# Attention output and router logits from one TensorE product per block, and a subtraction moved from VectorE to GpSimd

**Profile.** The page is one execution under the profiler, slowest core; times in us unless marked ns, Lnnn a source line. Parts: engine busy times, 40 slices in busy tenths (PEclk is TensorE's granted clock), DMA queues, the critical chain, the costliest instruction groups (busy, mean ns, idle before and its releaser), DMA issues.

```text
span 622.8 us, 10695 instructions
## 1 busy us (share of the span) xinstructions
PE 595.1 (96%) x3210; PEld 482.4 (77%) x3211; DVE 366.7 (59%) x852; ACT 290.4 (47%) x590; POOL 102.4 (16%) x203
## 2 busy tenths in 40 slices
PE   8799999988999999999899999998999999999995
PEld 6576777766888888888788888886888888888884
DVE  7488888884644744556525611376577776775420
ACT  4488788554555645656535322443322322331321
POOL 7144343521100000002302311000200000000102
PEclk9799999999999999999999999998999999999999
DMA  8878888749667457646932211201221112100011
GB/s 240 259 231 251 250 264 272 234 160 335 196 211 267 170 190 263 220 169 202 365 157 66 89 34 35 67 1 34 102 65 38 35 34 68 34 1 0 27 42 69
DMA packets 39174, 89.51 MB, mean 144 GB/s; under 512 B 3296, under 2 KB 14688, under 8 KB 38752
## 3 DMA queue, kind: packets, MB, share of 16 engines
q0 software_dynamic: 13552, 55.09, 25.7%
q1 hardware_dynamic: 25584, 33.94, 18.5%
HBM read 71.66 MB, written 17.36 MB: 143 GB/s over the span
## 4 chain that ended last, share of the span: by engine, by line
PE 77%; DVE 9%; DMA 5%; ACT 5%; issue 3%; POOL 1%; ACTq 0%; DVEq 0%; POOLq 0%; SPq 0%
PE wide L930 19%; PE wide L711 9%; PE wide L713 9%; PE wide L712 9%; PE bank L711 7%; PE bank L713 7%; PE bank L712 7%; DVE score L1346 3%; DMA k_sb<-k_in 2%; ACT prob L1025 2%; PE wide L813 2%; PE bank L772 2%; DMA raw<-wab_in 2%; DVE wbuf L1431 1%; PE wide L750 1%
## 5 line engine op out<-in xcount | busy, mean ns | idle before, releaser
L930 PE MATMUL wide<-x_op,w_op 128*128 128x512 f32 x504 | 119.9, 393 | 2.4 <-DVE w_op L1571 2.4
L930 PEld LDWEIGHTS wide<-x_op,w_op 128*128 128x128 f32 x504 | 95.7, 190 | 22.9 <-DVE w_op L1571 2.9
L1431 DVE TENSOR_TENSOR wbuf<-raw,wbuf 128x2048 f32 (+1 forms) x36 | 80.9, 2288 | 37.1 <-ACT wbuf L1048 36.1
L1048 ACT ACTIVATE wbuf<-raw 128x2048 f32 (+1 forms) x36 | 67.0, 1907 | 19.5 <-issue 6.9
L1025 ACT ACTIVATE prob<-score,negmax 128x256 f32<-128x256 f32 x96 | 47.8, 501 | 24.4 <-DVE negmax L1346 24.4
L1167 ACT ACTIVATE prod_s<-prod 128x512 fp32r<-128x512 f32 x24 | 15.3, 637 | 92.6 <-DVE prod L1624 74.0
L711 PE MATMUL wide<-wbuf,slot_xT 128*128 (+1 forms) x128 | 51.5, 403 | 3.6 <-DVE slot_xT L1439 2.4
L711 PE MATMUL bank<-wbuf,slot_hT 128*128 (+1 forms) x128 | 51.6, 403 | 0.5 <-DVE slot_hT L1444 0.5
L1444 DVE TENSOR_TENSOR slot_hT<-wide,slot_hT 128x1024 fp32r<-128x1024 f32 x15 | 18.4, 1224 | 54.2 <-ACT slot_hT L1070 54.2
L713 PE MATMUL bank<-wbuf,slot_hT 128*128 (+1 forms) x128 | 50.1, 392 | 0.0
L713 PE MATMUL wide<-wbuf,slot_xT 128*128 (+1 forms) x128 | 50.1, 391 | 0.0
(11 more groups left out here) (230 smaller groups left out, 1247.8 us busy)
## 6 DMA issues: line engine op xcount, KB each, us to landing
raw<-w_in POOLq DMA_DIRECT2D x12, 2048.0 KB, 10.0
raw<-w_in POOLq DMA_DIRECT2D x16, 512.0 KB, 5.7
raw<-wab_in POOLq DMA_DIRECT2D x3, 2048.0 KB, 10.2
w_raw<-wab_in SPq DMA_DIRECT2D x12, 512.0 KB, 3.5
k_sb<-k_in SPq DMA_DIRECT2D x12, 448.0 KB, 6.5
slot_x<-x_sorted SPq DMA_DIRECT2D x17, 257.0 KB, 2.8
y_sorted<-slot_y SPq DMA_DIRECT2D x16, 257.0 KB, 6.6
y_sorted<-zeros SPq DMA_DIRECT2D x12, 257.0 KB, 5.3
```

The lines of the kernel that those rows point to most:

```text
L930: last = nc.tensor.matmul(bank, w[left], t[right], start=fresh and not (k or left or right), stop=done and k == 1 and left == 1, skip_grou ...
L1048: nc.scalar.activation(dst, src if len(dst.shape) == 2 else src.unsqueeze(1), ACT.Copy).then_inc(s_hi[m], 1)
L1431: last = V.tensor_tensor(low[..., o:o + PART], src if len(hi.shape) == 2 else src.unsqueeze(1), hi, ALU.subtract)
```

**Starting point.**

- time, median of 3 (lowest, highest): 620.93 us (619.0, 621.57)
- profiled execution: its time, its span: 624.45 us, 622.8 us
- busy over the span: PE 595.1 us (96%), DVE 366.7 (59%), ACT 290.4 (47%), POOL 102.4 (16%)
- 60 to 80 us (attention), busy of 20 us: PE 18.95, DVE 17.43, ACT 16.84, POOL 7.44; DMA share 0.90; clock 1.00
- 80 to 100 us (attention), busy of 20 us: PE 19.12, DVE 16.67, ACT 16.31, POOL 7.91; DMA share 0.89; clock 1.00
- 180 to 200 us (expert slots), busy of 20 us: PE 20.00, DVE 10.19, ACT 9.23, POOL 1.65

**Task.**

```python
# attention: 8 heads, a token sees n_global=8 first tokens and n_local=96 behind it
a = softmax(scale * q @ k.T - slope[h] * dist, where kept)
x = (a / (sum(a) + 1e-9)) @ v                      # 1536 tokens x 512
# router and experts (top 1)
logits = x @ w_gate                                # 512 x 8
e_idx = argmax(logits); gate_w = softmax(logits)[e_idx]
eom = sigmoid(x @ w_output_gate)                   # 512 x 8
out[mask] = gate_w * eom[:, e] * (relu(x[mask] @ w1[e]) @ w2[e])
# last layer
return ((out @ w_a) * (out @ w_b)) @ w_out
```

**Patch.**

`wg` holds, for each pair of heads, the identity's 128 columns beside the 32 gate columns. One product per block of `oT` with these 160 columns gives x and the logits side by side, in PSUM areas of 256 columns a block that span two banks and share the middle bank between even and odd tiles. The four transposes go. VectorE's two readers take the new layout, and x is made one step earlier (lag 9, was 10). A product waits for the x of the tile before, the rank product for the x of its own tile. The unit columns are filled by four GpSimd copies at the start. The 16 low halves of the first expert go from VectorE (steps 2, 4, 6, 7) to GpSimd, two for each tile from tile 2 to 9, between `send` of the tile before and the loads and `place` of this one.

```diff
--- before.py
+++ after.py
@@ -128,7 +128,7 @@
         oT = at("oT", [P, PAIRS, P], F32, att + 48 * KB)
         tmp = at("tmp", [P, 8, COLS], F32, att + 50 * KB)
         zeros = at("zeros", [P, ROW], F32, misc + 30 * KB + 512)
-        wg = at("wg", [P, PAIRS, 4 * E], F32, att + 61 * KB)
+        wg = at("wg", [P, PAIRS, P + 4 * E], F32, att + 58 * KB + 512)
         scaled = at("scaled", [P, H, 2 * E], F32, att + 62 * KB)
         negmax = at("negmax", [P, 8], F32, att + 63 * KB)
         rowsum = at("rowsum", [P, 2, H], F32, att + 63 * KB + 64)
@@ -176,15 +176,17 @@
         tags = small("tags", [P, SLOTS, 2])
 
         pb = [psum(f"bank{i}") for i in range(4)]
-        pw = [psum("wide0", (P, 1024)), psum("wide1", (P, 1024))]
-        half = [pw[0][:, 0:512], pw[0][:, 512:1024], pw[1][:, 0:512], pw[1][:, 512:1024]]
-
-        score_ps = [pb[0], pb[1], half[2]]
+        wide = psum("wide", (P, 2048))
+        pw = [wide[:, 0:1024], wide[:, 1024:2048]]
+        half = [wide[:, 512 * i:512 * i + 512] for i in range(4)]
+
+        score_ps = [pb[0], pb[1], half[3]]
         probT_ps = [pb[2], pb[3]]
-        o_ps = [half[0], half[1]]
-        logit_ps = half[3][:, 0:H * 2 * E]
-        rank_ps = half[3][:, 256:256 + E]
-        closed_ps = half[3][:, 256 + E:256 + 2 * E]
+        o_ps = [half[0], half[2]]
+        both_ps = [wide[:, 0:1024].rearrange("p (c n) -> p c n", c=PAIRS),
+                   wide[:, 512:1536].rearrange("p (c n) -> p c n", c=PAIRS)]
+        rank_ps = half[1][:, 192:192 + E]
+        closed_ps = half[1][:, 192 + E:192 + 2 * E]
         count_ps = pb[0][:, 0:E]
 
         sxT_ps, y_ps, h_ps, hT_ps = pb[0], pb[1], pw[0], pw[1]
@@ -201,6 +203,7 @@
         s_const = sem("const_made")
         s_small = sem("numbers_loaded")
         s_gates = sem("gates_loaded")
+        s_units = sem("unit_columns_made")
         s_wide = sem("numbers_as_floats")
         s_masks = sem("masks_of_others_made")
         s_bias0 = sem("bias_of_first_made")
@@ -367,7 +370,7 @@
 
             return () if j % 2 else (j - 4, j - 3)
 
-        LAG_DEN, LAG_COPY, LAG_LOGIT, LAG_CHOICE, LAG_X, LAG_REXP, LAG_RANK = 6, 7, 7, 8, 10, 9, 11
+        LAG_DEN, LAG_COPY, LAG_LOGIT, LAG_CHOICE, LAG_X, LAG_REXP, LAG_RANK = 6, 7, 7, 8, 9, 9, 11
 
         def there(jw, first, tail):
 
@@ -387,7 +390,7 @@
 
         FIRST_PARTS = 8
         FIRST_PART = HALF // FIRST_PARTS
-        HIGH_AT, LOW_AT = (1, 3, 5, 6), (2, 4, 6, 7)
+        HIGH_AT = (1, 3, 5, 6)
         PARTS = ((), (2, 3), (0, 1, 2, 3), (0, 1, 2, 3), (0, 1, 2, 3), (0, 1))
 
         def first_part(it, i):
@@ -441,7 +444,7 @@
                 for par in range(2):
                     load_tile(b, par, par, True, b * QT + par - 2 if b else None)
                     if b == 0 and par == 0:
-                        sp.dma_start(wg[:], wg_d).then_inc(s_gates, 16)
+                        sp.dma_start(wg[:, :, P:P + 4 * E], wg_d).then_inc(s_gates, 16)
                     if b:
                         fill_slot(E + FIRST_FILLS + par)
                 for it in range(1, QT // 2):
@@ -565,6 +568,8 @@
             G.tensor_copy(ones_r[:], ones[:]).then_inc(s_const, 1)
             pool.wait_ge(s_const, 8)
             G.tensor_copy(lower_r[:], lower[:]).then_inc(s_const, 1)
+            for c in range(PAIRS):
+                G.tensor_copy(wg[:, c, 0:P], ident[:]).then_inc(s_units, 1)
 
             def load_quarter(n, i):
                 src = piece_source(n)
@@ -621,12 +626,23 @@
                     in_=x_cur[:, par, :], in_offset=None).then_inc(s_scat[par], 16)
 
 
+            def first_low(part):
+
+                m, index = divmod(part, FIRST_PARTS)
+                pool.wait_ge(s_first_hi[m], index + 1)
+                o = slice(index * FIRST_PART, (index + 1) * FIRST_PART)
+                G.tensor_tensor(wbuf[:, 0, m, 1, o], raw[:, m, o], wbuf[:, 0, m, 0, o].bitcast(F32),
+                                ALU.subtract).then_inc(s_first_lo[m], 1)
+
             PACED = {1: ((1, 0),), 2: ((1, 1),), 3: ((1, 2), (1, 3)), 5: ((2, 0),), 6: ((2, 1),), 7: ((2, 2),),
                      8: ((2, 3),), 9: ((3, 0), (3, 1)), 10: ((3, 2), (3, 3))}
 
             for t in range(T):
                 if t:
                     send(t - 1, (t - 1) % 2)
+                if 2 <= t < 2 + FIRST_PARTS:
+                    for part in (2 * t - 4, 2 * t - 3):
+                        first_low(part)
                 for n, i in PACED.get(t, ()):
                     if n > 1 and i == 0:
                         pool.wait_ge(s_first_lo[n - 2], FIRST_PARTS)
@@ -692,7 +708,7 @@
             pe.wait_ge(s_const, 5)
             def keep_warm(n):
                 for _ in range(n):
-                    nc.tensor.matmul(half[3][:, 0:P], ones[:], ones[:], start=True, stop=True)
+                    nc.tensor.matmul(half[1][:, 0:P], ones[:], ones[:], start=True, stop=True)
 
             keep_warm(WARM_UP)
 
@@ -780,6 +796,7 @@
                         if first and t == 0:
                             pe.wait_ge(s_const, 9)
                         pe.wait_ge(s_choice, 2 * it + t + 1)
+                        pe.wait_ge(s_x, 2 * it + t + 1)
 
                         nc.tensor.matmul(rank_ps, lower_r[:], chosen[:, par, :], start=True, stop=False)
                         nc.tensor.matmul(rank_ps, ones_r[:], chosen_sum[:, par, :], start=False, stop=True).then_inc(s_rank, 1)
@@ -802,16 +819,16 @@
                     if t is not None:
                         if first:
                             pe.wait_ge(s_gates, 16)
+                            pe.wait_ge(s_units, PAIRS)
                         pe.wait_ge(s_oc1, 2 * it + t + 1)
-                        for k in range(KD):
-                            nc.tensor.transpose(o_ps[t % 2][:, k * P:(k + 1) * P], oT[:, k, :], ident[:])
                         if not first or t:
+                            pe.wait_ge(s_x, 2 * it + t)
                             pe.wait_ge(s_rankc, 2 * it + t)
                         if not tail and 2 * it + t == CLOSED:
                             pe.wait_ge(s_gap, 1)
                         for c in range(PAIRS):
-                            last = nc.tensor.matmul(logit_ps[:, c * 4 * E:(c + 1) * 4 * E], oT[:, c, :],
-                                                    wg[:, c, :], start=True, stop=True)
+                            last = nc.tensor.matmul(both_ps[t % 2][:, c, 0:P + 4 * E], oT[:, c, :], wg[:, c, :],
+                                                    start=True, stop=True)
                         last.then_inc(s_lg, 1)
                     for jw in valued(j):
                         if there(jw, first, tail):
@@ -847,6 +864,7 @@
 
             pe.wait_ge(s_choice, T)
             pe.wait_ge(s_x, T)
+            pe.wait_ge(s_rankc, T)
             nc.tensor.matmul(count_ps, ones_r[:], chosen_sum[:, T % 2, :], start=True, stop=True).then_inc(s_count, 1)
             up_half(1, *first_up, range(3))
             pe.wait_ge(s_x, T)
@@ -1278,8 +1296,10 @@
             def unscale(tt, par):
                 dve.wait_ge(s_den, 2 * tt + 2)
                 dve.wait_ge(s_lg, tt + 1)
-                V.tensor_tensor(scaled[:], logit_ps.rearrange("p (h e) -> p h e", h=H),
-                                rden[:, par, :].unsqueeze(2).broadcast_to([P, H, 2 * E]), ALU.mult).then_inc(s_lgc, 1)
+                V.tensor_tensor(scaled[:].rearrange("p (c h) e -> p c h e", h=2),
+                                both_ps[par][:, :, P:P + 4 * E].rearrange("p c (h e) -> p c h e", h=2),
+                                rden[:, par, :].rearrange("p (c h) -> p c h", h=2).unsqueeze(3).broadcast_to(
+                                    [P, PAIRS, 2, 2 * E]), ALU.mult).then_inc(s_lgc, 1)
 
             def add_heads(tt, par):
                 dve.wait_ge(s_lgc, 2 * tt + 1)
@@ -1397,10 +1417,10 @@
                         if not first or t >= 2:
 
                             dve.wait_ge(s_scat[par], 16 * (it + t // 2))
-                        nc.vector.tensor_tensor(x_cur[:, par, 0:DM].rearrange("p (h d) -> p h d", h=H),
-                                                o_ps[par].rearrange("p (h d) -> p h d", h=H),
-                                                rden[:, par, :].unsqueeze(2).broadcast_to([P, H, D]),
-                                                ALU.mult).then_inc(s_x, 1)
+                        nc.vector.tensor_tensor(x_cur[:, par, 0:DM].rearrange("p (c h d) -> p c h d", c=PAIRS, h=2),
+                                                both_ps[par][:, :, 0:P].rearrange("p c (h d) -> p c h d", h=2),
+                                                rden[:, par, :].rearrange("p (c h) -> p c h", h=2).unsqueeze(3)
+                                                .broadcast_to([P, PAIRS, 2, D]), ALU.mult).then_inc(s_x, 1)
                     t = tile_at(j, LAG_RANK, first, tail)
                     if t is not None:
                         tt, par = 2 * it + t, t % 2
@@ -1411,15 +1431,6 @@
```

(9 more changed lines are left out.)

**Outcome.** New time over old: 1.020, so slower.

The kernel got slower: 634.5 us (median of 4, 632.4 to 637.15) against 619.99 us (median of 4). The ratio is 1.020, 95% interval 1.016 to 1.025, so the change costs about 10 to 15 us; the quotient of the two medians, 1.023, lies inside it. I forecast 614 us.

The account below looks back on a forecast made before the run. Attention was taken to be paced by a chain of waits through TensorE, VectorE and ScalarE, no engine alone. TensorE 4 us plus VectorE 4 us, less 1 us after attention, gave 7 us less: 614 us, range 607.5 to 620.5.

Parts of the forecast that it names:

- VectorE loses 10.9 us of subtractions: VectorE in attention: 16 subtractions of 0.684 us go from between the scores' reductions; 4 us counted as gained.
- the strongest way to the other side: Attention: GpSimd's subtractions take 3 us each or slow VectorE, `place` holds VectorE's queue 1.5 us; 629 us; slower had 0.09.
- GpSimd was to take 1.5 us for a subtraction of 128x512: GpSimd in attention: two a tile take 3.0 us, `place` comes at most about a microsecond later, off the path.
- TensorE was to need 0.5 us less a tile: TensorE in attention: eight 160-column instructions take about 1.1 us against 1.59; 6 us in twelve tiles, two thirds counted, 4 us.
- x one step earlier was to cost nothing: VectorE's steps in attention: making x one step earlier, like the strided PSUM reads, should cost nothing.
- What attention gains was to be kept behind it: After attention: TensorE is full, so the gain is kept except perhaps 1 us where loads of rows and weights end waits.

**Why the prediction was wrong.**

The prediction had the kernel 7 us faster. It took 634.5 us against 620.0, a ratio of 1.020 (1.016 to 1.025).

The main cause of the measured outcome is the move of the first expert's low halves to GpSimd. While GpSimd runs its two subtractions, 2.5 us a tile, a tiny VectorE instruction is held until they end: the negation of 8 logits took 1.31 us on average in eight tiles instead of 0.16. With only that move made, the kernel took 630.45 us against 618.93 (ratio 1.018, 1.014 to 1.022). Six tiles of attention, from the third tile's copy to `oT` to the ninth's, took 58.32 us instead of 53.81; with the whole change they took 60.31 us, and with only the new product and the earlier x 55.25 us. The ranking rests on these stretches: in the whole time the product and the earlier x alone took 628.78 us (ratio 1.011, 1.004 to 1.018), an interval that overlaps the other.

Point by point:

- VectorE loses 10.9 us of subtractions, and I counted 4 us gained. The work did go, but in VectorE's program every score of the step stands behind the held instruction: 8 tiles times 1.15 us are 9.2 us put into the path. Relief there was, but less than was put in: with the low halves alone on GpSimd, six tiles held VectorE for 7.5 us and became 4.5 us longer, so the 12 x 0.684 = 8.2 us of work taken out of them gave back about 3 us, if the hold counts in full. That is the share I had counted. The step that failed is that I summed the durations of VectorE and of GpSimd as if the two did not meet, and put the hold at nothing. I had named a slower VectorE beside GpSimd in the strongest way to the other side, with 629 us, but through `place`, GpSimd's small operations for the weight's denominator, coming late. `place` wasn't late: GpSimd still sat idle for 1.5 us a time (8.8 us, 6 times, from 44 to 108 us) waiting for ScalarE's exponentials. That 629 us lies near the measured time is luck.
- GpSimd was to take 1.5 us for a subtraction of 128x512. It took 1.29 us. The estimate was on the safe side and did not matter.
- TensorE was to need 0.5 us less a tile, since four transposes and eight small gate products become eight products of 160 columns. The transposes and gate products before took 1.59 us of the chain only in every second tile. In the tiles between, the transposes had run while TensorE waited for VectorE, and only the gate products stood in the chain, 1.08 us. The new product takes 1.35 and 1.30 us there: eight instructions 0.16 to 0.17 us apart, not 0.13. So it saved 0.24 us in one tile and lost 0.22 us in the next, and with x made equally early in both, six tiles took 55.25 us with the product and 54.99 us without it. This term of the sum was mis-sized: 4 us counted, nothing found. TensorE being busy for 19 of 20 us had not made it the engine that decides.
- x one step earlier was to cost nothing. It costs 1.18 us in six tiles and a ratio of 1.005 (1.002 to 1.009) when it is the only change: its 0.69 us fall into the step that already copies `probT` and ends the choice. In the whole change it is 1.98 us of the 6.50 that six tiles lose: with x late again they took 58.33 us. The busy shares couldn't tell; the order within the step could.
- What attention gains was to be kept behind it. What is lost is kept as well, and a little is added. The count product, through which the chain runs into the expert stage, comes 6.23 us after the last copy to `oT`, against 5.04 before; in the chain it now stands behind the last x and the last rank, the new waits. From the count to the end the two traces differ by under 1 us (496.5 and 497.4 us).

How the loss adds up: from the third to the eleventh tile 80.33 against 71.48 us, 8.9 us; the tail of attention 1.2 us; together 10.1 us. The interval of the ratio says 10 to 15 us. In the two profiled executions the spans differ by 630.7 - 622.8 = 7.9 us. The first two tiles took 1.6 us more in the one before, where a load of k came 4.1 us late for TensorE (2.3 us late after) and the granted clock stood at 0.50 behind it, for about 7 us (3 us after). That leaves 8.5 us, and the small differences at the start and behind the count make up the rest.

Why the medians lie 14.5 us apart and not 10 is only partly seen. The traced execution of the changed kernel is the fastest of its four, 632.4 us at a mean granted clock of 0.995; the others took 633.0 to 637.15 us at 0.986 to 0.991. Nine executions of the kernel before had 0.995 in the mean. What a fall of the clock can cost is seen in the trace of the kernel with only the low halves moved (mean clock 0.986): behind a hold of 2.15 us TensorE stood idle for 1.74 us, then the clock was 0.50 for about 10 us, and the stretch from the eleventh to the twelfth copy took 4.5 us more than before. Whether this happened in the other executions of the changed kernel, and whether the hold brings it on, no run shows. Nor does any run show the whole change without any hold: with the negation in another form the six tiles came down to 57.15 us, and the next instruction took over 0.76 us of the hold.

That the hold hangs on the kind of instruction is shown here. A plain tensor_scalar from SBUF to SBUF was held, and so was a product of two SBUF tensors; reductions and a tensor_scalar that also writes an accumulator were not, in the same 2.5 us. The Trainium skill, "SBUF — State Buffer", section "Who interferes with whom", gives the mechanism: VectorE and GpSimd share a pair of ports, the one that starts first has it for the whole instruction, and VectorE needs it for a tensor_scalar in its two-port mode, not in the form that writes out its accumulator, or for two SBUF inputs against a GpSimd instruction that reads SBUF. The trace agrees in all four kinds, 1.14 and 0.74 us held against 0.16 and 0.15 us not held. Had I applied it, a rival that holds the negation itself would have been in the forecast.

**What to carry to other kernels.**

Before work is moved to GpSimd, list the VectorE instructions that will run in the same microseconds, not how busy VectorE is: one 8-element instruction of the wrong kind, in front of a critical one, cost up to 2.15 of the 2.5 us of GpSimd's pair here. Where the engines form a ring, an operation moved by a step is judged by what stands beside it in that step, and two pieces of work are merged only after looking whether one of them ran in a wait. Compare kernels over a stretch of whole tiles at equal clock; here that separated effects of 1 us which the whole times, up to 12 us apart, hid.

**What the runs showed that I had not expected.**

- A VectorE instruction of 8 elements stood for 1.1 to 1.5 us on average in the tiles where GpSimd subtracted, up to 2.15 us, and the profile counts all of it as busy. VectorE's busy time in the whole span stayed at 367 us, though 10.9 us of its work had gone.
- It did not get in between GpSimd's two instructions. With the low halves alone on GpSimd, one negation started at 51.10 us, 0.95 us into the pair and so within its first subtraction of 1.29 us, and ended at 52.70, with the second.
- Four transposes with the identity cost 0.44 us behind other TensorE work and 0.66 us after a wait; a product of 160 columns costs 0.16 to 0.17 us an instruction where one of 256 columns costs 0.21.
